# One VectorE loop for units and single tiles, aligned in instruction memory, and a narrower wait ahead of the first block product

**Profile.** The page is one execution under the profiler, slowest core; times in us unless marked ns, Lnnn a source line. Parts: engine busy times, 40 slices in busy tenths (PEclk is TensorE's granted clock), DMA queues, the critical chain, the costliest instruction groups (busy, mean ns, idle before and its releaser), DMA issues.

```text
span 771.0 us, 14738 instructions
## 1 busy us (share of the span) xinstructions
PE 758.3 (98%) x4911; PEld 694.5 (90%) x4913; DVE 474.7 (62%) x944; ACT 243.3 (32%) x438; POOL 147.1 (19%) x174
## 2 busy tenths in 40 slices
PE   9999999999999999999999999999999999999995
PEld 6888899999999999999999999999989899898983
DVE  3457777766745688886468888876863542533310
ACT  2445453443433222222342232333203331322201
POOL 3578233433200000000001000000022213041210
PEclk9999999999999999999999999999999999999998
DMA  9999122122124212223533213150242514130010
GB/s 208 228 229 184 43 68 76 48 82 82 42 82 158 75 43 80 59 64 117 168 107 89 79 44 82 41 206 1 84 142 92 206 41 137 63 127 27 16 39 4
DMA packets 102095, 72.46 MB, mean 94 GB/s; under 512 B 46366, under 2 KB 87710, under 8 KB 101920
## 3 DMA queue, kind: packets, MB, share of 16 engines
q1 hardware_dynamic: 82928, 51.77, 25.5%
q0 software_dynamic: 4544, 16.33, 6.2%
q10 hardware_dynamic: 14576, 3.74, 2.8%
HBM read 63.14 MB, written 9.74 MB: 95 GB/s over the span
## 4 chain that ended last, share of the span: by engine, by line
PE 92%; SPq 3%; issue 1%; DVE 1%; DMA 1%; ACT 0%; DVEq 0%; POOL 0%; ACTq 0%; POOLq 0%
PE wide L1681 25%; PE bank L1709 19%; PE bank L2421 14%; PE bank L279 13%; PE wide L453 10%; PE wide L958 2%; SPq L627 1%; PE bank L891 1%; PE wide L925 1%; PE bank L453 1%; DMA v_nat<-in_v_dram 1%; PE bank L948 1%; PE wide L327 1%; PE bank L856 1%; PE wide L1756 1%
## 5 line engine op out<-in xcount | busy, mean ns | idle before, releaser
L2421 PE MATMUL bank<-expert_whl,hTh 128*128 128x512 f32 (+1 forms) x256 | 81.0, 397 | 2.4 <-DVE hTl L2356 2.4
L279 PE MATMUL bank<-xTh,expert_whl 128*128 128x384 f32 x320 | 82.2, 335 | 0.0
L453 PE MATMUL wide<-xs,wh_up 128*128 128x384 f32 x308 | 78.6, 336 | 0.0
L1183 ACT ACTIVATE hh<-hid 128x384 fp32r<-128x384 f32 x48 | 25.2, 525 | 132.8 <-DVE hid L1345 130.6
L1681 PE MATMUL wide<-x1h,wh_up 128*128 128x384 f32 x192 | 65.4, 341 | 0.0
L1681 PE MATMUL wide<-x1h,wl_up 128*128 128x384 f32 x192 | 64.7, 337 | 0.0
L1681 PE MATMUL wide<-x2h,wh_up 128*128 128x384 f32 x192 | 64.5, 336 | 0.2 <-DVE hid L1345 0.2
L1681 PE MATMUL wide<-x1l,wh_up 128*128 128x384 f32 x192 | 64.7, 337 | 0.0
L1681 PE MATMUL wide<-x2h,wl_up 128*128 128x384 f32 x192 | 64.4, 335 | 0.0
L1681 PE MATMUL wide<-x2l,wh_up 128*128 128x384 f32 x192 | 64.3, 335 | 0.0
L2320 DVE SCALAR_TENSOR_TENSOR hTl<-bank,hTh 128x384 fp32r<-128x384 f32 x40 | 22.3, 558 | 61.1 <-ACT hTh L2231 61.1
(11 more groups left out here) (351 smaller groups left out, 1619.8 us busy)
## 6 DMA issues: line engine op xcount, KB each, us to landing
expert_raw<-in_moe_w_dram SPq DMA_DIRECT2D x12, 1024.0 KB, 5.4
raw_up<-in_moe_w_a_dram SPq DMA_DIRECT2D x36, 256.0 KB, 3.2
raw_up<-in_moe_w_b_dram SPq DMA_DIRECT2D x36, 256.0 KB, 3.8
raw_out<-in_moe_w_out_dram SPq DMA_DIRECT2D x36, 256.0 KB, 2.7
q_nat<-in_q_dram SPq DMA_DIRECT2D x16, 256.0 KB, 5.9
k_nat<-in_k_dram SPq DMA_DIRECT2D x29, 128.0 KB, 5.6
x_rows<-x POOLq DMA_DIRECT2D x2, 1548.0 KB, 6.7
v_nat<-in_v_dram ACTq DMA_DIRECT2D x22, 128.0 KB, 5.3
```

The lines of the kernel that those rows point to most:

```text
L279: ins = pe.matmul(self.ps_h[j % 4][:, 0:WIDE], w, self.xT[not lead][part == 1][:, t, :], start=(n == 0), stop=(n == 3 * KD - 1), skip_grou ...
L453: last = pe.matmul(ps[:, 0:HALF], w[par][:, at], xs[:, X_OF[n], part, c, :], start=(start and last is None), stop=(stop and c == 1 and w i ...
L1183: act.activation(hh[par][:, half * HALF:half * HALF + HALF], hid[half][:, :], ACT.Copy).then_inc(s_hh, 1)
L2421: ins = pe.matmul(ps, a, w, start=(first and made == 0), stop=(last and made == 3 * len(left) - 1))
```

**Old kernel.**

- time, median of three runs: 772.41 us (772.17 to 773.8)
- profiled execution: its time, its span: 772.84 us, 771.0 us
- TensorE matmul busy: 758.3 us, 98%
- TensorE weight load busy: 694.5 us, 90%
- VectorE busy: 474.7 us, 62%
- ScalarE busy: 243.3 us, 32%
- GpSimd busy: 147.1 us, 19%
- chain that ended last: PE: 92%
- chain that ended last: SPq, issue, DVE, DMA: 3%, 1%, 1%, 1%

**Task.**

```python
# B, H, S, D = 4, 8, 576, 64; 2304 tokens of 512
scores = q @ k.transpose(0, 1, 3, 2) / sqrt(D)
ret = (scores * Dmat) @ v                     # Dmat: gamma_h ** (i - j), lower triangle
x = ret.transpose(0, 2, 1, 3).reshape(2304, 512)
x = ((x @ w_a) * (x @ w_b)) @ w_out           # 512 -> 1536 -> 512
logits = x @ w_gate + modality_bias[modality_id]
e_idx = argmax(logits, axis=1); gate_w = softmax(logits)[e_idx]
for e in range(8):                            # w1 512 -> 1024, w2 1024 -> 512
    mask = e_idx == e
    out[mask] = gate_w[mask, None] * (maximum(x[mask] @ w1[e], 0) @ w2[e])
```

**Change tried.** VectorE's loop over the units and its loop over the single tiles become one loop with both branches, the helper that ScalarE uses already, and the beginning of that loop is aligned in instruction memory by `addr_align` with 256 as the size of a block, offset 0 and no no-op instructions allowed. In retention, the low part of the raw weights of block 0 gets a semaphore of its own, s_wl1. TensorE waits for that one ahead of P1, and for s_wl (the low part of the sums, behind it on VectorE) and for the split activations only ahead of P6.

```diff
     def low_raw(dve, F, par):
         dve.wait_ge(s_wh1, F + 1)
-        dve.tensor_tensor(wl_up[par][:, 0:512], raw_up[par][:, 0:512], wh_up[par][:, 0:512].bitcast(F32), ALU.subtract)
+        return dve.tensor_tensor(wl_up[par][:, 0:512], raw_up[par][:, 0:512], wh_up[par][:, 0:512].bitcast(F32),
+                                 ALU.subtract)
...
+    s_wl1 = sem("s_wl1")
...
             if n == ALL - 3:
-                strassen["low_raw"](dve, 0, 0)
+                strassen["low_raw"](dve, 0, 0).then_inc(s_wl1, 1)
                 strassen["low_sums"](dve, 0, 0)
...
             if n == ALL - 2:
 
+
+                pe.wait_ge(s_wl1, 1)
+                strassen["product"](pe, 0, P1, bank[0], True, False)
                 pe.wait_ge(s_wl, 1)
                 pe.wait_ge(s_xsl, PRODUCTS)
-                strassen["product"](pe, 0, P1, bank[0], True, False)
                 strassen["product"](pe, 0, P6, bank[1], True, False)
...
-    def each_unit_by_itself(eng, units, total, whole, single):
-        with eng.Fori(1, UNITS) as u:
-            with eng.If(u < units):
-                whole(u)
-        with eng.Fori(1, UNITS) as u:
-            with eng.If(u >= units):
-                with eng.If(u * OPEN < total):
-                    single(u)
-
...
         next_split(OPEN - 1)
-        each_unit_by_itself(dve, units, total, unit, rest)
+
+        dve.addr_align(256, offset=0, max_nops=0)
+        each_unit(dve, units, total, unit, rest)
```

**After the run.** Run time stayed within half a per cent, down by 0.43%.

The changed kernel takes 769.5 us (median of six runs, 768.76 to 770.96) against 772.97 us for the kernel before in the same series (six runs). The ratio of the two is 0.9957, with a 95% interval of 0.9945 to 0.9969: 3.3 us faster, between 2.4 and 4.3 us.

A forecast was written before the change was run, and what follows sets the result against it. TensorE was taken to bound the kernel, busy for 758.3 of 771.0 us. From 772.4 us, 0.7 us for the first block product and 2.2 us for the single tile came off, giving 769.5 us, range 768.7 to 771.3.

The forecast's parts named there:

- 2.2 us from the single tile: TensorE's 2.4 us wait for hTl ahead of the single tile goes; a hidden TensorE branch may take back some tenths.
- The wait ahead of the first block product (0.7 us): In retention, P1 reads none of the sums whose low part it awaits; starting at 85.70 gains 0.7 us.
- The empty turns (0.75 us each at most, nine of them): VectorE's 6.74 us gap before the single tile: four turns end the first loop, five open the second.
- One loop leaves one step of 1 to 2 us: Merged VectorE loop is ready at about 750, makes hTl from 752.8 to 753.5, and TensorE doesn't stop.
- the sum: Forecast total: 772.4 - 0.7 - 2.2 = 769.5 us, both gains on the path that ends last.
- The rival: Skipped code or new loop address costs VectorE several us at five unit starts; TensorE stalls; 774 us; slower 0.07.
- four chunks of slack: After each unit, VectorE's jump over single-tile code falls into idle time, 1.5 us and more per hTl.

**Why the prediction was right.**

**The outcome.** The change was forecast to bring 772.4 us down to 769.5 us, with 0.7 us from the first block product and 2.2 us from the single tile, the one tile of tokens that is left behind the units. It measured 769.5 us against 772.97 us, ratio 0.9957 (0.9945 to 0.9969), 3.3 us less. That the absolute time agrees to the tenth is luck: the forecast started from 772.4 us and took 2.9 us off. The main cause, by the profiles, is VectorE's loop. TensorE waited 2.4 us for the low part of the single tile's hidden values, because VectorE was 6.7 us in empty turns of two loops; with one aligned loop VectorE was ready 3.5 us before its input, and TensorE's wait is gone. The second cause is the wait of 0.7 us ahead of the first block product. In time the two are not told apart so clearly: the narrower wait alone gave 1.6 us (0.9 to 2.4) where 0.7 was forecast, and the whole change 3.3 us, so some 1.7 us are left for the loop where 2.2 was forecast. No kernel had the aligned single loop without the narrower wait, and the intervals allow the forecast's share for the loop.

**The wait ahead of the first block product (0.7 us) was read rightly.** The first block product (P1) uses raw weights alone, but TensorE waited for the low part of the sums as well. With the narrower wait alone P1 started right behind the matmuls ahead of it, no other wait appeared, and the kernel was faster by 1.6 us (0.9 to 2.4). That is more than the wait it removed. Among executions whose mean granted clock was 0.996 or more it was 0.8 us, a rough sorting that makes chance in the clock a likely reason and doesn't show it.

**The empty turns (0.75 us each at most, nine of them) were read rightly.** The records of the kernel before show four turns of 0.73 us that end the first loop and five of 0.68 us that open the second. With three more empty turns between the loops VectorE's gap grew from 6.7 to 8.3 us, TensorE's wait from 2.4 to 4.0 us and the time by 1.8 us. That shows that turns of VectorE which do no work at all set the time.

**"One loop leaves one step of 1 to 2 us" held only because of the alignment, which the sum gave no part.** That was the gap in the reasoning. With the loops merged and no alignment the kernel took 791.5 us, 18 us more than before: the jump back and the jump over the unit's code took 3.3 us each, so that the wait of TensorE was 2.8 us and not zero. Each of the two jumps came with two packets of the queue that fetches instructions. With the alignment alone the time did not move (ratio 0.9997), and the loop kept its gap of 6.6 us. With the changed kernel's alignment moved from slot 0 to slot 240 of a block it took 791.2 us. So neither part alone gives the gain. The merged loop of some 340 instructions was fast where it lay in two blocks of 256 and slow where it lay in three; these are the two places that were tried. The two loops before, each shorter, had fast jumps (0.25 to 0.35 us) with and without alignment.

**The rival was right in its mechanism and wrong in its place and size.** It said that a new address might cost VectorE several us at each of five unit starts, that TensorE would stall about 1 us each time, and that the kernel would take 774 us (its own terms give 774.5). Without the alignment the jump back did cost 3.4 to 6.2 us at four of the five unit starts, and nothing at the first, but TensorE had no wait there: VectorE has four chunks of slack at the start of a unit, as the forecast had said for small delays. The loss came behind the single tile, where VectorE walks its three last empty turns at some 9 us each and ends at 790.7 us, long after TensorE at 772.0.

**The cost of the alignment was overlooked and hidden.** The branch over the padding takes 3.1 us at the entry to the loop (579.7 us), and the first hTl of the units comes after 5.7 us of idle time. TensorE needs the first hTl only four chunks later, and lost nothing.

**Why 3.9 us at the last gate were not 3.9 us of time.** From the single tile's first activation to ScalarE's last gate it took 13.6 us before and 9.7 us after: 2.4 us of wait and 1.5 us because the clock was at 1.2 GHz for part of the single tile before and at 2.4 GHz after. But TensorE's sequencer came to its end only 2.4 us earlier (17.7 us after that activation in place of 20.2). The kernel with the narrower wait alone has the same 2.4 us wait and, in its profile, no fall of the clock in the single tile: its last gate comes 12.2 us and its sequencer's end 19.7 us after that activation. So of the 2.4 us at the end some 0.4 us are the clock and 2.0 us are the wait, by these three profiles. That is close to the 2.2 us of the forecast. TensorE's eight empty turns of 0.75 us end the changed kernel. With four turns in place of nine in TensorE's last loop the kernel took 767.97 us, ratio 0.9932 (0.9915 to 0.9948), and GpSimd's drain behind the last store ended it. Neither the clock nor these turns were in the sum.

**What two profiles can't tell.** TensorE's wait for a transfer of v near the start was 1.0 us in the profiled execution before, 0.5 us in the one after and none in that with the narrower wait alone. The change has no part in it, so the difference between two profiled executions isn't all the change.

**What stays open.** How often the clock falls in the middle of the kernel varies from one execution to the next, and the runs are too few to say whether the change alters it. The gain of the aligned loop by itself was not measured, and the place of the loop was tested at two offsets, the slow one in a single execution.

**What to carry to other kernels.**

A run-time loop costs each engine its empty turns, 0.5 to 1.1 us each here even where no code has to be fetched, and they count where another engine waits for what comes behind them, at the end of the kernel too: look at the sequencers' last records, not only at the last store. Before two loops are merged, count the instructions of the merged one and align it so that it lies in as few instruction blocks as can be: with nothing changed but the loop's address the kernel took 769.5 or 791.2 us. A gap in the trace that "issue" ends, together with a rising number of packets in the instruction queue, is how a jump that has to fetch code shows itself.

**What the runs showed of the hardware.**

- A jump of VectorE takes about 0.25 to 0.35 us where no code is fetched, and mostly 3.4 us where it is (2.2 us for the shortest of the three in a turn, once 5.3 and once 6.2 us). The instruction queue moved 0.48 MB in place of 0.16 MB in the kernels that paid for such jumps. The Trainium skill, page "Runtime: NRT & Kernel Launch", section "Instruction fetch mechanics", says that a taken branch out of the two blocks held is an instruction stall. The traces agree: two packets of the queue lie within such a jump (748.4 to 751.7 us with the loop merged and not aligned).
- An empty turn costs TensorE's sequencer 0.75 us, and its jump over the code of a third tile 1.7 to 2.2 us.
- After TensorE's stop at the single tile the granted clock fell to 1.2 GHz for 3.4 us in three profiles (stops of 2.4, 2.8 and 4.0 us) and did not fall in three others (2.2, 2.4 and 2.8 us). In the profiles of the changed kernel, of the narrower wait alone and of the fewer turns it fell between 540.2 and 543.0 us, where there was no stop, but 16 products of only 8 columns had just run or were running (538.5 to 540.3 us in the changed kernel); the same products stand in the other profiles without a fall. One such fall costs about 1.7 us, an estimate from 3.4 us at half the clock. Of 27 executions of the kernel before, those with a mean clock of 0.996 or more had spans of 770.0 to 771.5 us, those with 0.994 had 771.3 to 773.4 us. That is as much as half of the gain measured here, so a change of this size needs several runs, and a look at the clock of each.
- A fall in the last tile moved the end by less: counted from the tile's first activation, TensorE's sequencer came to its end 0.4 us later with the fall than without where both had a wait of 2.4 us (20.2 against 19.7 us), and 1.4 us later where both had 2.8 us (21.5 against 20.1 us).
